# Closing a program's block without the drain of GpSimd's transfer queue

**Trace summary.** The page is one execution under the profiler, slowest core; times in us unless marked ns, Lnnn a source line. Parts: engine busy times, 40 slices in busy tenths (PEclk is TensorE's granted clock), DMA queues, the critical chain, the costliest instruction groups (busy, mean ns, idle before and its releaser), DMA issues.

```text
span 915.7 us, 11775 instructions
## 1 busy us (share of the span) xinstructions
PE 768.6 (84%) x4541; PEld 641.9 (70%) x4541; DVE 496.7 (54%) x963; ACT 331.2 (36%) x657; POOL 128.7 (14%) x127
## 2 busy tenths in 40 slices
PE   0029910399999999899999999999999999999995
PEld 0015500188888888787888888888989898988885
DVE  4999999999899975866453454341111111212010
ACT  6932100354545434534453452333122222223120
POOL 0201100000000032410000000013232222323231
PEclk9999965599999999999999999999999999999998
DMA  9982120456666656427423430160000000000000
GB/s 380 373 270 83 69 87 0 122 147 172 185 180 165 188 161 206 141 81 238 147 96 104 128 106 9 73 207 1 35 0 35 1 26 9 18 18 9 26 1 35
DMA packets 46756, 99.19 MB, mean 108 GB/s; under 512 B 11616, under 2 KB 29920, under 8 KB 44384
## 3 DMA queue, kind: packets, MB, share of 16 engines
q1 hardware_dynamic: 41056, 79.37, 28.3%
q0 software_dynamic: 5632, 18.94, 5.9%
HBM read 60.32 MB, written 18.94 MB: 87 GB/s over the span
## 4 chain that ended last, share of the span: by engine, by line
PE 69%; DVE 19%; DMA 3%; ACT 3%; issue 2%; SPq 2%; POOL 1%; DVEq 0%
PE moe_bank L557 17%; PE moe_bank L558 17%; PE moe_bank L559 17%; PE bank L1347 4%; DVE rows L1056 3%; DVE rows L1057 3%; PE bank L1381 3%; DVE gates L1059 2%; PE bank L1397 2%; PE bank L1313 2%; DVE gates L1032 2%; DVE gates L1060 2%; DMA gates<-a_im 1%; PE bank L1401 1%; PE bank L1353 1%
## 5 line engine op out<-in xcount | busy, mean ns | idle before, releaser
L1934 DVE TENSOR_TENSOR u_sb<-x_in,moe_bank 128x512 f32<-128x512 f32 x48 | 33.0, 688 | 229.1 <-PE moe_bank L559 229.1
L1772 POOL TENSOR_TENSOR hid_lo<-u_sb,hid_hi 128x512 fp32r<-128x512 f32 x48 | 62.4, 1299 | 357.9 <-ACT hid_hi L1829 357.9
L557 PE MATMUL moe_bank<-xT_hi,w_hi 128*128 128x512 f32 x264 | 104.8, 397 | 0.0
L558 PE MATMUL moe_bank<-xT_lo,w_hi 128*128 128x512 f32 x264 | 104.8, 397 | 0.0
L559 PE MATMUL moe_bank<-xT_hi,w_lo 128*128 128x512 f32 x264 | 104.0, 394 | 0.0
L1326 PE MATMUL bank<-early_w_out,early_w3T 128*128 128x384 f32 x128 | 45.4, 512 | 66.3 <-DMA early_w_out<-w_out 62.9
L1326 PEld LDWEIGHTS bank<-early_w_out,early_w3T 128*128 128x128 f32 x128 | 24.9, 199 | 86.3 <-issue 65.0
L1848 ACT COPY x_in<-moe_bank 128x512 f32<-128x512 f32 x48 | 28.1, 586 | 143.7 <-PE moe_bank L559 143.7
L559 PE MATMUL moe_bank<-w_hi,hid_lo 128*128 128x384 f32 x192 | 64.5, 336 | 0.0
L557 PE MATMUL moe_bank<-w_hi,hid_hi 128*128 128x384 f32 x192 | 64.4, 335 | 0.0
L558 PE MATMUL moe_bank<-w_lo,hid_hi 128*128 128x384 f32 x192 | 64.4, 335 | 0.0
(11 more groups left out here) (219 smaller groups left out, 1641.1 us busy)
## 6 DMA issues: line engine op xcount, KB each, us to landing
stage<-w SPq DMA_DIRECT2D x10, 1536.0 KB, 8.3
ks<-mags SPq DMA_DIRECT2D x48, 144.0 KB, 2.8
x_sorted<-early_zero POOLq DMA_DIRECT2D x8, 772.0 KB, 21.9
qs<-gates SPq DMA_DIRECT2D x40, 146.2 KB, 2.7
gates<-a_re SPq DMA_DIRECT2D x4, 1170.0 KB, 12.3
gates<-a_im SPq DMA_DIRECT2D x4, 1170.0 KB, 14.7
x_in<-x_sorted SPq DMA_DIRECT2D x24, 193.0 KB, 3.0
spare<-k SPq DMA_DIRECT2D x4, 1152.0 KB, 5.4
```

What stands on the lines that cost most here:

```text
L557: nc.tensor.matmul(out, l_hi, r_hi, start=first, stop=False)
L558: nc.tensor.matmul(out, l_hi, r_lo, start=False, stop=False)
L1772: nc.gpsimd.tensor_tensor(hid_lo[:, f], u_sb[:, f % 2], hid_hi[:, f].bitcast(F32), ALU.subtract).then_inc(u_lo_ready, 1)
L1934: nc.vector.tensor_tensor(u_sb[:, f % 2], a_sb[:, f % 2], bank_b[f % 2][:, :], ALU.mult).then_inc(u_ready, 1)
```

**Old kernel.**

- time, median of three: 917.78 us (916.23 to 918.56)
- time of the profiled execution: 917.5 us
- its span in the profile: 915.7 us
- granted TensorE clock, mean: 0.966 of full speed
- TensorE matmul busy: 768.6 us (84%)
- VectorE busy: 496.7 us (54%)
- ScalarE busy: 331.2 us (36%)
- GpSimd busy: 128.7 us (14%), 127 instructions
- transfers by GpSimd's queue (q0, software_dynamic): 5632 packets, 18.94 MB

**Reference program.**

```python
def _attn_ref(q, k, v, a_re, a_im):              # 4 batches, 8 heads, 768 steps, head size 48
    mag = np.sqrt(a_re * a_re + a_im * a_im)
    scale = np.minimum(mag, 0.999) / (mag + 1e-06)
    a_re_n, a_im_n = (a_re * scale, a_im * scale)
    for t in range(S):
        ar, ai = (a_re_n[:, :, t, :, None], a_im_n[:, :, t, :, None])
        new_re = ar * S_re - ai * S_im
        new_im = ar * S_im + ai * S_re
        kv = np.einsum('bhd,bhe->bhde', k[:, :, t], v[:, :, t])
        S_re, S_im = (new_re + kv, new_im)
        y[:, :, t] = np.einsum('bhd,bhde->bhe', q[:, :, t], S_re)

def _moe_ref(x, modality_id, w_gate, modality_bias, w1, w2):   # 3072 x 384, 8 experts, hidden 1024
    logits = x @ w_gate + modality_bias[modality_id]
    e_idx = np.argmax(logits, axis=1)
    gate_w = softmax(logits)[np.arange(N), e_idx]              # softmax written out in full
    for e in range(E):
        mask = e_idx == e
        h = np.maximum(x[mask] @ w1[e], 0.0)
        out[mask] = gate_w[mask, None] * (h @ w2[e])

def _moe2_ref(x, w1, w2, w3, w_out):
    return ((x @ w1) * (x @ w2) @ w3) @ w_out
```

**Patch.** The block that holds all engines' streams is opened with a flag by which its closing leaves out the drain of GpSimd's transfer queue. The streams themselves, their waits on the 24 scatters among them, stay as they are.

```diff
         first = attention(nc, sem, io, shapes, L, R, W)
         general = recurrence(nc, sem, io, shapes, L, R, W)
         last = experts(nc, sem, io, shapes, L, R, W)
-        block = ctx.enter_context(nc.Block())
+        block = ctx.enter_context(nc.Block(no_gpsimd_drain=True))
```

**Forecast.** TensorE bounds the kernel to 905.91 us, then the last scatter lands at about 909.3 us and 6.4 us follow to the end. Taking 3.7 us of drain off: 917.8 - 3.7 = 914.1 us, range 911.8 to 917.6 us.

**After the run.** Faster: a run takes 0.54% less time than it did.

The kernel after takes 912.08 us (median of 17 executions, 910.90 to 915.50) against 917.24 us for the kernel before in the same rounds: a ratio of 0.9946, 95% interval 0.9935 to 0.9956. That is faster by 0.54%, or 5.2 us by the medians; the forecast took its gain off 917.78 us, the median of three. In the profiled executions (912.0 us and 917.5 us) the span fell from 915.7 to 910.2 us.

What follows compares the result with a forecast made beforehand.

Steps and rivals of the forecast that it cites:

- the last landing: Last scatter's landing at about 909.3 us, 2.6 us after its issue; 6.4 us before the span's end at 915.7 us.
- bounded it at 5.4 us: Behind the last landing: up to 5.4 us left for the drain and whatever else ends the program.
- about two thirds of that, 3.7 us: Estimated share of the drain in the 5.4 us, taken off 917.8 us to give 914.1 us.
- waking and for the closing barrier: GpSimd's waking and the block's closing barrier: under 1 us, judged by 0.3 us at the program's start.
- the program's own ending: Whatever else ends the program after the landing, such as clearing its many semaphores; shares the 5.4 us with the drain.
- a fixed cost: GpSimd's closing drain: the queue is empty when it begins, so its cost was called fixed.
- The strongest case against: Empty-queue drain costs well under 1 us, the program's ending stays: 917.3 us, no change; within 0.3% given 0.40.
- the 6.4 us: From the last landing to the span's end: no named instruction runs; GpSimd wakes, closing drains and barrier run, program ends.
- slower was next to excluded: Nothing before 909 us can move, so slower only by scatter between executions (916.23 to 918.56 us); chance 0.02.

Runs made afterwards that it cites:

- the drains all along the stream: Kernel before, closing drain kept, with drains added along GpSimd's stream from the first fills to the last stage's scatters; one execution, 912.72 us.

**Why the prediction was right, and which term was mis-sized.**

The prediction was 914.1 us (911.8 to 917.6), faster; 912.08 us was measured.

**Where the change acts: right.** The forecast held that nothing ahead of the last landing can move and that all of the drain lies on the path behind it. With a single drain put back at the end of GpSimd's stream, and the rest as changed, the kernel took 917.71 us, 0.9999 times the kernel before (0.9982 to 1.0016). The main cause of the gain is that one instruction: 5.956 us in the kernel before, absent from the kernel after. From the last scatter's issue to the end of the span, 8.99 us became 2.99 us. A drain placed in GpSimd's idle time instead cost nothing that shows (910.89 us).

**The size: too small.** The forecast said that no row prices the drain, bounded it at 5.4 us and gave it about two thirds of that, 3.7 us. Each of the three was off, and the mis-sized term is the last: 3.7 us for a drain of 5.956 us, of which 5.2 us show in the medians. A row prices it, under the source line that the block's closing carries: 5956 ns. The bound was too tight, because under 1 us had been set aside for waking and for the closing barrier: GpSimd passes its last wait at 909.27 us, starts to drain at 909.49 us and is through at 915.45 us, and the span ends at 915.68 us, so 0.45 us are all that is not drain. Nothing was to be deducted for the program's own ending, clearing semaphores among it. No row stood behind the two thirds: that the time lay within the range is owed to its lower end of 911.8 us, 0.3 us under the measured 912.08 us, and so in part to luck. The measured 5.2 us by the medians (0.44% to 0.65% of 917 us by the interval, 4.0 to 6.0 us) lie below the 6.0 us that the tails of the two profiles differ by, at the edge of the interval. Executions of one kernel scatter by more than 4 us, and the issue of the last scatter by more than 5 us between profiles of all the kernels here (905.3 to 910.6 us), so whether 5 or 6 us come through is not settled.

**Why an idle queue costs 6 us: the forecast called it a fixed cost, and it is none.** A second drain right behind the first took 34 ns. The drain pays for each transfer that GpSimd has issued since its last drain, though all have landed and been waited for. At a queue with nothing outstanding (the line of the last column was put through the rows of 8 scatters, 24 and 72; its values for 4, 8 fills, 16 and 96 were written down before those runs):

| transfers issued since the last drain | drain | 34 ns + 82.3 ns each |
|---|---|---|
| 0 (right behind another drain) | 34 ns | 34 ns |
| 4 | 387 ns | 363 ns |
| 8 scatters / 8 large fills | 700 / 719 ns | 692 ns |
| 16 plain stores | 1349 ns | 1351 ns |
| 24 scatters | 2006 to 2021 ns | 2009 ns |
| 72, the kernel before | 5953 to 5956 ns | 5960 ns |
| 96 | 7262 ns | 7935 ns |

The kernel before issues 72 transfers from GpSimd: 8 zero fills, 16 stores of the last weights, 24 row scatters and 24 output scatters. Two explanations were given up on the way. A fixed price plus 36 ns for each transfer asked for 4.2 us after 24, and 2.02 us were measured; it rested on a row that began before the last scatter ahead of it was issued. A price by kind of transfer asked for 0.90 us after 16 plain stores, and 1.35 us were measured.

**What stays open.** Why 96 transfers cost 0.7 us less than the line, as if 88 were paid for. A levelling off would explain it, but one point doesn't show it. What the drain does for a transfer in those 82 ns is not seen either; the trace of the kernel before shows no packet of any queue from 909 us on. Nor does a run show whether the work left undone falls due later; GpSimd's drain at the start of the program took 188 ns in both kernels (view of L2126, kernel before):

```profile
L2126 POOLq DRAIN  x1: 188/188/188, 0.3 to 0.3; - x1
```

**The other side.** The strongest case against was a drain of well under 1 us at an empty queue, with the 6.4 us as the program's own ending. As to the drain it would have been near for a program that issues up to about eight transfers from GpSimd (0.70 us), and 72 make it wrong; the ending took 0.45 us. That slower was next to excluded held.

The Trainium skill, page "Perfetto Trace Analysis", section "Sequencer-only Instruction (DRAIN, etc)", says that such an instruction's start is reported once its semaphores are satisfied. By that a wait on semaphores is not in the row of 5956 ns. The trace agrees: the last wait for the scatters is a row of its own, over at 909.29 us, and the drain's row starts at 909.49 us. A wait of the drain itself for transfers under way does lie in its row: behind eight fills the row is 33.2 us long.

The Trainium skill, page "VectorE: DVE Perf Modes", section "The DRAIN you can't avoid", tells of boilerplate drains of about 12 ns, constant, on all five engines, from what the runtime puts around a program. Whoever takes a block's closing drains for such ones would call them free. This case's opening drains are near that on four engines (7 to 10 ns) and not on GpSimd (188 ns). The closing ones are not: 128 ns on SyncE, 507 ns to 3.3 us on VectorE, ScalarE and TensorE, where they span the engine's last work, and 5956 ns on GpSimd.

**What to carry to other kernels.**

Count the transfers issued from GpSimd: where its stream waits for all of them itself, as here, a closing drain costs some 82 ns for each (from 4 to 72 of them), behind the last landing, and it can be left out. Where it must stay, put one drain of GpSimd into its idle time shortly before the end: with one ahead of the last of six output blocks the closing drain fell from 5.96 to 0.39 us and the kernel took 913.43 us, 0.9960 times the kernel before. The time between the last landing and the end of the span is worth reading in any kernel: the view of the source line under which the closing is recorded names what fills it.

**What the runs showed of the hardware that was not expected.**

- A drain of GpSimd with nothing outstanding costs 34 ns plus about 82 ns for each transfer issued since the last one, from 4 to 72 transfers, and nearly the same for a 128-row scatter (82 to 88 ns), a plain 192 KB store (82 ns) and a 772 KB fill (86 ns); a drain resets the count.
- It does wait for transfers under way: behind eight fills it ended at 63.34 us, 0.38 us after the last landing. Only half of its work is done meanwhile. An estimate put through the drains with transfers still under way, 1 to 72 since the last drain: about 41 ns for each transfer from the end of the last issue on, then, once the last one has landed, another 41 ns for each and 34 ns. That gives the end of each drain whose last landing the trace has to within 20 ns. After 24 transfers 1.03 us were left behind the landing; with 72 the first half (3.0 us) outlasted the landing (1.6 us) and hid it, 5.96 us in all from the end of the last issue. No run was made to test this.
- A drain's row can begin before the scatter ahead of it is issued (905.04 against 905.27 us), or before several are: a row of 12.66 us among the drains all along the stream spans six. Its duration holds those issues too. Here only the drains behind a wait for the landing gave a clean price.
- GpSimd's drains had no visible effect on other engines where its own stream had slack: seven of them between single scatters left the last two blocks at 62.51 us.
